# Token MLP of a clustered mixer: residual rows turned by DMA in 16-bit halves, the first products of both batches ahead of the second products

## The chip, the cores and the metric

The kernel runs on one core of a Trainium2 chip. TensorE multiplies 128x128 tiles (PE in the profile, PEld its weight loads), VectorE (DVE), ScalarE (ACT) and GpSimd (POOL) do the elementwise work, and SyncE (SP) issues all DMAs of this kernel on one queue. The engines run side by side and wait for each other on semaphores. The metric is the device time in microseconds; three runs of the kernel before had a median of 650.64 us.

## The reference

Three stages follow each other, all in 32-bit floats, with batch 2, 8 heads, 768 positions (S), head size 64 and model width 512:

```python
# 1. attention: each query sees the keys of its own cluster
mask = q_assign[:, :, :, None] == k_assign[:, :, None, :]
scores = where(mask, scale * q @ k.T, -1e9)
x = softmax(scores) @ v                  # (B, S, 512)
# 2. token MLP, then channel MLP
h = max(xt @ w_tok1, 0) @ w_tok2         # xt: x with positions last
u = x + h.transpose(0, 2, 1)
x = u + max(u @ w_ch1, 0) @ w_ch2
# 3. theta = x @ w_theta; x*cos, x*sin mixed over positions; a last MLP
```

The change is at the seam of the first stage and the token MLP: the sum u = x + h.

## The kernel before

Attention runs over eight pairs of heads (pairs 0 to 3 are batch 0, 4 to 7 batch 1), some 28 us each. For a pair, GpSimd splits raw q and k into a high and a low part (`split_qk`), SyncE copies the parts into stacked operands (`stack`) and brings the one-hot cluster rows in (`oh_in`), TensorE makes scores, turns the probabilities and multiplies by v, and VectorE writes the result to `x_tok`, positions on the partitions (`x_out`, counted by `s_x`, two to a pair). The pair in the middle is a hardware loop on each engine.

A product of 32-bit operands is three matmuls over high and low parts (`product`). The token MLP has two products for each batch. The first (`token_in`) contracts positions: x times w_tok1, in six tiles of 128 positions, into two PSUM banks. It needs x split: four tiles of batch 0 are split by GpSimd into `x_early`, the rest by ScalarE (`x_hi`) and VectorE (`x_lo`) into `x_s`. ScalarE and VectorE then take relu and its low part into `h_s`. The second product (`token_out`) makes eight tiles of h, with model width on the partitions and 384 positions along the row. VectorE adds x to each tile and writes `act_u`. For that sum x is needed with the model width on the partitions, while `x_tok` has positions there. The kernel before turns it on TensorE (`x_transposes`, 24 blocks of 128x128 for a batch); ScalarE copies the blocks from PSUM to `x_t`.

The order is written out by hand on each engine. On TensorE, before:

```python
x_transposes(0); token_out(0)
for t in range(NT): token_in(1, t)
x_transposes(1); token_out(1)
```

`x_s` and `h_s` hold one batch at a time. After the token MLP, `u_lo` and `u_hi` split u, and the channel MLP runs over four chunks of 384 positions. Its weights come through a `stage` buffer with two slots: SyncE loads slot n when the chunk two before has been split, GpSimd (w_ch1) or ScalarE and GpSimd (w_ch2) split them.

Later the same kernel already turns other rows by DMA: `split_halves` on GpSimd writes the upper and the lower 16 bits of 32-bit numbers apart, a DMA transpose on SyncE (`token_major`) turns both, and `join_halves` on GpSimd puts them together.

Of the kernel before, what the change touches and what calls it, by code (L numbers as in the profile page):

```python
# [23 lines left out]
P = 128  # L24
# [22 lines left out]
def clustered_mixer(nc, q, k, v, cent, tok1, tok2, ch1, ch2, theta_w, tok_r, tok_i, ch, out):  # L47
    with ExitStack() as ctx:
# [14 lines left out]
        halves = sb(ctx, "halves", [P, 2, DT, P], U16)  # L63
        halves_t = sb(ctx, "halves_t", [P, 2 * DT, P], U16)
# [9 lines left out]
        with ExitStack() as a:  # L74
            x_tok = sb(a, "x_tok", [P, NP * NT, P], F32)
            tok1_s = sb(a, "tok1_s", [P, 2, NT, 256], F32R)
            tok2_s = sb(a, "tok2_s", [P, 2, JT, S], F32R)
            with ExitStack() as a1:
# [110 lines left out]
        s_xt_pe = sem("s_xt_pe")  # L189
        s_xt = sem("s_xt")  # L190
# [83 lines left out]
        XT_BANK = (2, 3, 4, 5, 6, 7)  # L274
# [4 lines left out]
        def _(sp):  # L279
# [38 lines left out]

            def pair(p, first=False, last=False):
# [5 lines left out]
                stack(p + 1, 0)  # L325
                sp.wait_ge(s_pv, 4 * p + 2)
# [12 lines left out]
            with sp.Fori(1, NP - 2) as p:  # L339
                pair(p)  # L340
# [4 lines left out]

            def token_major(n):
# [3 lines left out]
                sp.dma_start_transpose(halves_t[:], halves[:].rearrange("p h d n -> p (h d n)")  # L350
                                       ).then_inc(s_halves_t, 16)

            for n in range(W_CH1[3], W_R[0]):
                load_weights(n)
# [19 lines left out]
        def _(pool):  # L374
# [56 lines left out]

            def pair(p, first=False, scaled=True, last=False, weights=()):
# [19 lines left out]
            with pool.Fori(1, NP - 2) as p:  # L452
                pair(p)
# [19 lines left out]
            def split_halves(n):  # L473
# [4 lines left out]
                pool.tensor_copy(halves[:], act_u[:, chunk * CH:(chunk + 1) * CH].bitcast(U16).rearrange(  # L478
                    "p (d n h) -> p h d n", d=DT, h=2)[:, :, :, i * P:(i + 1) * P]).then_inc(s_halves, 1)

            def join_halves(n):
                pool.wait_ge(s_halves_t, 16 * (n + 1))
                if n >= NT:
                    pool.wait_ge(s_z32, n - NT + 1)
                pool.tensor_copy(x2_tok[:, n % NT, :].bitcast(U16).rearrange("p (c h) -> p h c", h=2),
                                 halves_t[:].rearrange("p (h d) c -> p h (d c)", h=2)).then_inc(s_x2_tok, 1)
# [29 lines left out]
        def _(pe):  # L516
# [197 lines left out]
            def token_in(b, t):  # L714
# [5 lines left out]
                if t == 0:  # L720
                    arrived(pe, W_TOK1)
                    pe.wait_ge(s_exp, NG - 1)
                    if b:
                        pe.wait_ge(s_h, JT * b)
                xs = [x_early[:, t, i, :].rearrange("p (h c) -> p h c", h=4) if early else
                      x_s[:, i, :].rearrange("p (h t c) -> p h t c", h=4, t=NT)[:, :, t, :] for i in range(2)]
                for j in range(JT):
                    ws = [tok1_s[:, i, t, j * P:(j + 1) * P] for i in range(2)]
                    mm = product(ps[:, j, :].rearrange("p (h c) -> p h c", h=4), ws[0], ws[1], xs[0], xs[1],
# [3 lines left out]

            def x_transposes(b):
                for i in range(2 * DT):
                    half, d = i // DT, i % DT
                    n = 2 * DT * b + i
                    if i >= len(XT_BANK):
                        pe.wait_ge(s_xt, n - len(XT_BANK) + 1)
                    elif b:  # L740
                        pe.wait_ge(s_u, 2 * DT * b)
                        pe.wait_ge(s_xt, 2 * DT * b)
                    elif i == 2:
                        pe.wait_ge(s_pt[0], NG)
                    elif i == 3:
                        pe.wait_ge(s_pt[1], NG)
                    elif i == 4:
                        pe.wait_ge(s_x, 2 * NP)
                    elif i == 5:
                        pe.wait_ge(s_oh_rows, NP)  # L750
                    for t in range(HT):
                        mm = pe.transpose(ps[:, XT_BANK[i % len(XT_BANK)], t * P:(t + 1) * P],  # L752
                                          x_tok[:, (4 * b + d) * NT + half * HT + t, :], ident[:])
                    mm.then_inc(s_xt_pe, 1)
# [740 lines left out]
```

## Time and profile before

| | |
|---|---|
| median of three runs | 650.64 us (649.74 to 651.31) |
| profiled execution | 650.38 us |
| its span, first to last instruction | 648.4 us |
| TensorE busy | 642.1 us (99%), mean granted clock 0.994 |
| VectorE busy | 346.9 us (54%) |
| ScalarE busy | 291.4 us (45%) |
| GpSimd busy | 189.7 us (29%) |
| 16 DMA engines, SyncE's queue | 30.0% of the span |

A busy engine in the table is an average over the stages: attention loads all engines, the channel MLP nearly TensorE alone. TensorE's busy time is modelled, since matmuls are pipelined, so a stretch is measured from the start of one block to the start of the next. An L with a number is the line in the kernel; many operations stand in helpers (L519 to L521 are the three matmuls of `product`, L898 is ScalarE's `copy`, L271 and L390 GpSimd's low and high part of a split). A row of the timeline gives start and length in us; in brackets stands the engine's idle time before it and what ended it.

### The profile page before, as it was taken

The numbers are of one execution on the slowest core, as the hardware profiler recorded it, in microseconds if no ns is written. First come the engines' busy times: TensorE is split into PE (matmuls) and PEld (weight loads), VectorE is DVE, ScalarE is ACT, GpSimd is POOL, SyncE is SP. The second block draws the span as 40 slices with busy tenths as digits, with TensorE's granted clock in tenths as the row PEclk, the third lists the DMA queues.
The fourth block names the chain that finished last, engine by engine and source line by source line (L and its number), as shares of the span: only waits on it lengthen the run. The fifth ranks groups of instructions, "written<-read, shape, count | busy, mean of one in ns | idle before, by whom it ended". The sixth has DMA issues, their size and how long they took to land.

```text
span 648.4 us, 10699 instructions
## 1 busy us (share of the span) xinstructions
PE 642.1 (99%) x3914; PEld 571.3 (88%) x3914; DVE 346.9 (54%) x562; ACT 291.4 (45%) x527; POOL 189.7 (29%) x115
## 2 busy tenths in 40 slices
PE   8999999999999999999999999999999999999998
PEld 7767767776777769999999999999999999999997
DVE  5778787787888765343032022222398556651142
ACT  5777777776767754434013013112657245510010
POOL 5673315142247353044021022200374510060000
PEclk8999999999999999999999999999999999999999
DMA  6486654756456411013010010100732120000022
GB/s 222 98 206 179 158 120 124 177 112 158 85 146 130 151 51 50 0 54 110 1 32 17 1 32 16 49 1 0 163 115 16 33 82 0 2 1 1 3 95 97
DMA packets 30798, 50.04 MB, mean 77 GB/s; under 512 B 15824, under 2 KB 19920, under 8 KB 30768
## 3 DMA queue, kind: packets, MB, share of 16 engines
q1 hardware_dynamic: 30768, 49.62, 30.0%
q8 instruction: 21, 0.34, 0.2%
q14 instruction: 9, 0.07, 0.0%
HBM read 24.15 MB, written 3.15 MB: 42 GB/s over the span
## 4 chain that ended last, share of the span: by engine, by line
PE 93%; DVE 4%; ACT 2%; issue 1%; DMA 1%; POOL 0%; POOLq 0%; DVEq 0%
PE ps L521 19%; PE ps L519 19%; PE ps L520 19%; PE ps L576 10%; PE ps L594 10%; PE ps L564 6%; PE ps L565 5%; DVE turn L1410 1%; PE ps L602 1%; PE ps L752 1%; PE ps L540 1%; DMA stage<-tok_r_dram 1%; PE ps L555 1%; PE ps L691 1%; ACT tok_r_s L898 0%
## 5 line engine op out<-in xcount | busy, mean ns | idle before, releaser
L933 ACT ACTIVATE prob<-ps,neg_max 128x768 f32<-128x768 f32 x96 | 86.5, 901 | 35.7 <-DVE neg_max L1234 35.6
L1234 DVE TENSOR_REDUCE neg_max<-ps 128x1 f32<-128x768 f32 x96 | 90.5, 949 | 13.8 <-PE ps L565 12.9
L1056 ACT ACTIVATE g_s<-ps 128x384 fp32r<-128x384 f32 x48 | 23.6, 492 | 139.4 <-PE ps L521 139.4
L521 PE MATMUL ps<-u_s,ch_s 128*128 128x384 f32 (+1 forms) x256 | 85.5, 334 | 0.0
L519 PE MATMUL ps<-u_s,ch_s 128*128 128x384 f32 (+1 forms) x256 | 85.5, 334 | 0.0
L520 PE MATMUL ps<-u_s,ch_s 128*128 128x384 f32 (+1 forms) x256 | 85.5, 334 | 0.0
L576 PE MATMUL ps<-ident,prob 128*128 128x128 f32 x576 | 84.0, 275 | 0.2 <-DVE pt L1244 0.2
L576 PEld LDWEIGHTS ps<-ident,prob 128*128 128x128 f32 x576 | 67.9, 141 | 15.7 <-ACT prob L933 6.0
L564 PE MATMUL ps<-ka,qa 128*128 128x384 f32 x192 | 74.4, 388 | 0.0
L595 PE MATMUL ps<-pt,v_s 128*64 128x384 f32 x192 | 68.8, 494 | 0.0
L594 PE MATMUL ps<-pt,v_s 128*64 128x384 f32 x192 | 68.7, 494 | 0.0
L1372 DVE TENSOR_TENSOR act_u<-ps,act_u 128x384 f32<-128x384 f32 (+1 forms) x32 | 16.9, 555 | 93.6 <-PE ps L521 93.6
L1367 DVE SCALAR_TENSOR_TENSOR g_s<-ps,g_s 128x384 fp32r<-128x384 f32 x48 | 26.8, 557 | 73.3 <-ACT g_s L1056 73.3
L565 PE MATMUL ps<-kb,qb 80*128 80x384 f32 x192 | 65.6, 342 | 0.0
L521 PE MATMUL ps<-g_s,ch_s 128*128 128x384 f32 x192 | 64.2, 334 | 0.0
L519 PE MATMUL ps<-g_s,ch_s 128*128 128x384 f32 x192 | 64.2, 334 | 0.0
L520 PE MATMUL ps<-g_s,ch_s 128*128 128x384 f32 x192 | 64.2, 334 | 0.0
L1244 DVE COPY pt<-ps 128x384 f32<-128x384 f32 x96 | 52.2, 543 | 18.5 <-PE ps L576 18.4
L898 ACT ACTIVATE pt<-ps 128x384 f32<-128x384 f32 x96 | 46.9, 489 | 18.2 <-PE ps L576 17.0
L594 PEld LDWEIGHTS ps<-pt,v_s 128*64 128x64 f32 x192 | 23.7, 136 | 28.8 <-issue 27.1
L519 PEld LDWEIGHTS ps<-u_s,ch_s 128*128 128x128 f32 x256 | 48.0, 188 | 0.0
L520 PEld LDWEIGHTS ps<-u_s,ch_s 128*128 128x128 f32 x256 | 48.0, 188 | 0.0
(162 smaller groups left out, 1327.9 us busy)
## 6 DMA issues: line engine op xcount, KB each, us to landing
stage<-ch_dram SPq DMA_DIRECT2D x9, 768.0 KB, 4.7
qa<-pair_s SPq DMA_DIRECT2D x30, 192.0 KB, 3.0
ka<-pair_s SPq DMA_DIRECT2D x30, 192.0 KB, 4.0
raw<-q_dram SPq DMA_DIRECT2D x8, 384.0 KB, 3.1
raw<-k_dram SPq DMA_DIRECT2D x8, 384.0 KB, 4.5
v_s<-v_dram SPq DMA_DIRECT2D x16, 192.0 KB, 2.4
out_dram<-act_u SPq DMA_DIRECT2D x16, 192.0 KB, 1.9
qb<-pair_s SPq DMA_DIRECT2D x15, 192.0 KB, 3.4
```

What stands on the lines that cost most here:

```text
L519: pe.matmul(o, a_lo, b_hi, start=start, stop=False)
L520: pe.matmul(o, a_hi, b_lo, start=False, stop=False)
L521: return pe.matmul(o, a_hi, b_hi, start=False, stop=stop)
L564: pe.matmul(o, qa[:, j, t * P:(t + 1) * P], ka[:, j, keys], start=True, stop=False)
L565: mm = pe.matmul(o, qb[0:D + C, j, t * P:(t + 1) * P], kb[0:D + C, j, keys], start=False, stop=True)
L576: mm = pe.transpose(ps[:, 4 + u, i * P:(i + 1) * P], prob[:, s % 2, (HT * u + i) * P:(HT * u + i + 1) * P], ident[:])
L594: pe.matmul(ps[0:D, 6, 0:HS], v_s[:, j, t, :], pt[:, half, t, :], start=(t == 0), stop=(t == NT - 2))
L595: mm = pe.matmul(ps[D:P, 6, 0:HS], v_s[:, j, t + 1, :], pt[:, half, t + 1, :], start=(t == 0), stop=(t == NT - 2))
L898: return act.activation(o, i, ACT.Copy)
L933: act.activation(prob[:, s % 2, :].rearrange("p (c k) -> p c k", c=2), ps[:, 2 * (s % 2):2 * (s % 2) + 2, 0:HS], ACT.Exp, bias=neg_max[:, ...
L1234: dve.tensor_reduce(neg_max[:, s % 12:s % 12 + 1], ps[:, slot:slot + 2, 0:HS], AX.XY, ALU.max, negate=True).then_inc(s_max, 1)
L1244: dve.tensor_copy(pt[:, q_half, HT:NT, t * P:(t + 1) * P], ps[:, 5, 0:HS].rearrange("p (k q) -> p k q", k=HT)).then_inc(s_pt[1], 1)
```

## The change

`x_transposes`, its copies on ScalarE and the semaphores of both are gone. In their place each pair of `x_tok` (768 positions by 128) is turned in three steps: `split_x` on GpSimd writes upper and lower 16-bit halves of the pair's 768 numbers a partition apart, `turn_x` on SyncE is one DMA transpose of 12 blocks, and `join_x` on GpSimd puts the halves together, for batch 0 into `x_t` (which has room of its own now), for batch 1 into the half of `act_u` that the sum will overwrite in place. The buffers are slots of `x2_tok`, not in use yet, and `turning`, which was `halves` and `halves_t`.

Pairs 0 to 3 are split, turned and joined during attention, one pair behind, and pair 4 is split and turned there (`split_x` and `join_x` behind `split_qk`, `turn_x` behind the first `stack`). Pairs 5 and 6 are split and turned when GpSimd has done `x_early`. Before it splits pair 7, GpSimd waits for all low parts of batch 1 (`s_xs`); then come the last split of w_ch1 and the joins of pairs 4 to 7. On SyncE the last w_ch1 load now stands behind the turns of pairs 5 and 6.

TensorE does both first products, batch 1's into two other PSUM banks, and then both second products. ScalarE and VectorE split batch 1 before the relu of batch 0, the first three tiles ahead of the end of pair 7. `h_s` holds both batches. The loops over middle pairs are written out on SyncE and GpSimd.

```diff
-        halves = sb(ctx, "halves", [P, 2, DT, P], U16)
-        halves_t = sb(ctx, "halves_t", [P, 2 * DT, P], U16)
+        turning = sb(ctx, "turning", [P, 2 * 2 * DT * P], U16)
+        halves = turning[:, 0:2 * DT * P].rearrange("p (h d n) -> p h d n", h=2, d=DT)
+        halves_t = turning[:, 2 * DT * P:].rearrange("p (b c) -> p b c", c=P)
...
-                h_s = sb(a2, "h_s", [P, 2, JT, DM], F32R)
-                x_t = sb(a2, "x_t", [P, 2, DT, HS], F32)
+                h_s = sb(a2, "h_s", [P, B, 2, JT, DM], F32R)
...
-        XT_BANK = (2, 3, 4, 5, 6, 7)
+        slots = [x2_tok.reshape([P, NT * DM])[:, i * S:(i + 1) * S].bitcast(U16) for i in range(4)]
+        X_HALVES = (3, 3, 3, 3, 3, 0, 3, 0)
+        X_TURNED = {5: 2, 6: 1}
+        X_SEM = (0, 0, 0, 0, 0, 1, 0, 1)
+        X_LANDED = (16, 32, 48, 64, 80, 16, 96, 32)
+
+        def x_turned(p):
+            to = slots[X_TURNED[p]] if p in X_TURNED else turning[:, 0:2 * S]
+            return to.rearrange("p (b q) -> p b q", q=P)
...
+            def turn_x(p):
+                sp.wait_ge(s_x_halves, p + 1)
+                if 0 < p <= DT:
+                    sp.wait_ge(s_x_rows, p)
+                if p == NP - 1:
+                    sp.wait_ge(s_x_rows, DT + 1)
+                sp.dma_start_transpose(x_turned(p), slots[X_HALVES[p]]).then_inc(s_x_halves_t[X_SEM[p]], 16)
...
                 stack(p + 1, 0)
+                if 0 < p <= DT + 1:
+                    turn_x(p - 1)
                 sp.wait_ge(s_pv, 4 * p + 2)
                 load_v(p + 1, 0)
...
             load_weights(W_CH1[2])
-
+            turn_x(5)
+            turn_x(6)
+            load_weights(W_CH1[3])
+            turn_x(7)
...
+            def split_x(p):
+                pool.wait_ge(s_x, 2 * p + 2)
+                if p and p != DT + 1:
+                    user = p - 1 if p <= DT else p - 2
+                    pool.wait_ge(s_x_halves_t[X_SEM[user]], X_LANDED[user])
+                pool.tensor_copy(slots[X_HALVES[p]].rearrange("p (h t c) -> p h t c", h=2, t=NT),
+                                 x_tok[:, p * NT:(p + 1) * NT, :].bitcast(U16).rearrange("p t (c h) -> p h t c", h=2)
+                                 ).then_inc(s_x_halves, 1)
+
+            def join_x(p):
+                pool.wait_ge(s_x_halves_t[X_SEM[p]], X_LANDED[p])
+                if p < DT:
+                    rows = x_t[:].bitcast(U16).rearrange("p s d (n h) -> p s d n h", h=2)
+                else:
+                    rows = act_u[:, 2 * CH:4 * CH].bitcast(U16).rearrange("p (s d n h) -> p s d n h", s=2, d=DT, h=2)
+                if p == DT:
+                    pool.wait_ge(s_h_pe, JT)
+                    pool.wait_ge(s_x, 2 * NP)
+                pool.tensor_copy(rows[:, :, p % DT, :, :].rearrange("p s n h -> p h s n"),
+                                 x_turned(p).rearrange("p (h s t) c -> p h s (t c)", h=2, s=2)).then_inc(s_x_rows, 1)
...
+                elif p <= DT:
+                    split_x(p - 1)
+                    join_x(p - 1)
+                elif p == DT + 1:
+                    split_x(DT)
...
-            pool.wait_ge(s_x, 2 * NP)
+            split_x(DT + 1)
+            split_x(DT + 2)
+            pool.wait_ge(s_xs, 2 * NT - EARLY)
+            split_x(DT + 3)
             split_weights(W_CH1[3])
+            for p in range(DT, NP):
+                join_x(p)
             pool.wait_ge(s_u_pe, 2 * DT * B)
-            pool.wait_ge(s_xt, 2 * DT * B)
...
-                    pe.wait_ge(s_exp, NG - 1)
-                    if b:
-                        pe.wait_ge(s_h, JT * b)
+                    pe.wait_ge(s_exp, NG - 1 + b)
...
+                    mm = product(ps[:, JT * b + j, :].rearrange("p (h c) -> p h c", h=4), ws[0], ws[1], xs[0], xs[1],
...
-            x_transposes(0)
-            token_out(0)
             for t in range(NT):
                 token_in(1, t)
-            x_transposes(1)
-            token_out(1)
+            for b in range(B):
+                token_out(b)
...
+            x_hi(0, EARLY + 1)
+            o_odd_out(4 * NP - 1)
+            for t in range(NT):
+                if t == 0:
+                    act.wait_ge(s_x, 2 * NP - 1)
+                if t == HT:
+                    act.wait_ge(s_x, 2 * NP)
+                if t == EARLY:
+                    act.wait_ge(s_h_pe, JT)
+                x_hi(1, t)
...
+            for t in range(HT):
+                x_lo(1, t)
...
+            for n in range(2 * DT * B):
+                dve.wait_ge(s_u_pe, n + 1)
+                dve.wait_ge(s_x_rows, DT * (n // (2 * DT)) + n % DT + 1)
+                tile = act_u[:, n * HS:(n + 1) * HS]
+                dve.tensor_tensor(tile, ps[:, 4 + n % 4, 0:HS], tile if n >= 2 * DT else x_t[:, n // DT, n % DT, :],
+                                  ALU.add).then_inc(s_u, 1)
+                if n == 2 * DT + 3:
+                    u_lo(0, 1)
```

TensorE, between the first product of batch 0 (L519, out of `x_s`) and the second (out of `h_s`), before, with the first product of batch 1 as the last row:

```order
L519 MATMUL ps<-x_s,tok_s 128x512
L520 MATMUL ps<-x_s,tok_s 128x512
L521 MATMUL ps<-x_s,tok_s 128x512
L752 MATMUL ps<-ident,x_tok 128x128 x6
L752 MATMUL ps<-ident,x_tok 128x128 [waits s_pt0]
...
L519 MATMUL ps<-tok_s,h_s 128x384 [waits s_xt,s_h,w_split1]
...
L519 MATMUL ps<-x_s,tok_s 128x512 [waits s_exp,s_h,w_split0,s_xs]
```

And now, where L573 to L575 are the same three matmuls:

```order
L573 MATMUL ps<-x_s,tok_s 128x512
L574 MATMUL ps<-x_s,tok_s 128x512
L575 MATMUL ps<-x_s,tok_s 128x512
L573 MATMUL ps<-x_s,tok_s 128x512 [waits s_exp,w_split0,s_xs]
...
L573 MATMUL ps<-x_s,tok_s 128x512 [waits s_xs]
...
L573 MATMUL ps<-tok_s,h_s 128x384 [waits s_pt0,s_h,w_split1]
...
L573 MATMUL ps<-tok_s,h_s 128x384 [waits s_u,s_h,w_split1]
```

The transposes (L752) are gone, batch 1's first product stands directly behind batch 0's, and the wait for `s_h` that stood ahead of it went to the second products.

GpSimd, from the last tile of `x_early` to the first w_ch2 split (ch_s is the weights' tensor, shared by name with w_ch1's), before:

```order
L390 TENSOR_TENSOR x_early<-x_tok,one 128x512
L465 TENSOR_TENSOR x_early<-x_tok,x_early 128x512 [waits s_x_early]
L390 TENSOR_TENSOR ch_s<-stage,one 128x1536 [waits s_stage1,s_x]
L271 TENSOR_TENSOR ch_s<-stage,ch_s 128x1536 [waits w_split5]
L271 TENSOR_TENSOR ch_s<-stage,ch_s 128x3x512 [waits w_split6,s_xt,s_u_pe]
```

And now (L461 is `split_x`, L474 `join_x`; x_tok is also the name under which `x2_tok`'s slots go):

```order
L515 TENSOR_TENSOR x_early<-x_tok,x_early 128x512 [waits s_x_early]
L461 COPY x_tok<-x_tok 128x1536 [waits s_x]
L461 COPY x_tok<-x_tok 128x1536 [waits s_x_halves_t0,s_x]
L461 COPY x_tok<-x_tok 128x1536 [waits s_x_halves_t1,s_x,s_xs]
L414 TENSOR_TENSOR ch_s<-stage,one 128x1536 [waits s_stage1]
L273 TENSOR_TENSOR ch_s<-stage,ch_s 128x1536 [waits w_split5]
L474 COPY act_u<-turning 128x2x2x384 [waits s_x,s_h_pe,s_x_halves_t0]
L474 COPY act_u<-x_tok 128x2x2x384 [waits s_x_halves_t1]
L474 COPY act_u<-x_tok 128x2x2x384 [waits s_x_halves_t0]
L474 COPY act_u<-turning 128x2x2x384 [waits s_x_halves_t1]
L273 TENSOR_TENSOR ch_s<-stage,ch_s 128x3x512 [waits w_split6,s_u_pe]
```

Three splits and four joins came in; the third split and all behind it stand behind the wait for `s_xs`, and the last w_ch1 split (w_split5) no longer waits for `s_x`.

SyncE in the middle of a pair, from the last stack copy of the first head to its one-hot rows, before, inside the loop:

```order
L299 DMA kb<-pair_s 64x768
...
L290 ISA [waits s_pv]
L290 DMA v_s<-v_dram 128x384
...
L305 DMA qb<-oh_rows 16x768 [waits s_oh_rows]
L305 DMA kb<-oh_rows 16x768
```

And now, written out:

```order
L310 DMA kb<-pair_s 64x768
L336 DMA_TRANSPOSE turning<-x_tok 128x12x128 [waits s_x_rows,s_x_halves]
L301 DMA v_s<-v_dram 128x384 [waits s_pv]
L316 DMA qb<-oh_rows 16x768 [waits s_oh_rows]
L316 DMA kb<-oh_rows 16x768
```

One transpose came in between the stack copy and the load of v, in pairs 1 to 5.

## Rows read from the trace of the kernel before

**Rows 1.** Chain of waits by time: start us, us, engine, tensor, line

```profile
248.59 2.62 PE ps L752 x24
267.74 2.62 PE ps L752 x24
...
463.53 0.70 DVE turn L1410
...
471.18 2.26 DVE turn L1410
```

**Rows 2.** TensorE by time: start us, us, line, operation, out<-in, shapes, count

```profile
248.42 2.78 PE L752 MATMUL ps<-ident,x_tok 128*128 128x128 f32 x24
250.96 0.43 PE L519 MATMUL ps<-tok_s,h_s 128*128 128x384 f32 x1
...
259.37 0.39 PE L519 MATMUL ps<-x_s,tok_s 128*128 128x512 f32 x1
...
267.58 2.78 PE L752 MATMUL ps<-ident,x_tok 128*128 128x128 f32 x24
270.12 0.42 PE L519 MATMUL ps<-tok_s,h_s 128*128 128x384 f32 x1
...
278.55 0.33 PE L519 MATMUL ps<-u_s,ch_s 128*128 128x384 f32 x1
```

**Rows 3.** GpSimd in order of time

```profile
127.69 1.47 POOL L400 TENSOR_TENSOR raw<-raw,scale 128x768 f32<-128x768 f32 x1 [16.49 <-DMA raw<-k_dram]
...
235.22 1.27 POOL L465 TENSOR_TENSOR x_early<-x_tok,x_early 128x512 fp32r<-128x512 f32 x1
247.87 2.75 POOL L390 TENSOR_TENSOR ch_s<-stage,one 128x1536 fp32r<-128x1536 f32 x1 [11.37 <-DVE x_tok L1261]
250.69 3.50 POOL L271 TENSOR_TENSOR ch_s<-stage,ch_s 128x1536 fp32r<-128x1536 f32 x1
```

**Rows 4.** SyncE's DMA queue in order of time, the pair from 104.6

```profile
114.70 0.96 SPq L299 DMA_DIRECT2D kb<-pair_s  x1
119.92 0.34 SPq L290 DMA_DIRECT2D v_s<-v_dram  x1
...
121.84 0.58 SPq L305 DMA_DIRECT2D kb<-oh_rows  x1
```

**Rows 5.** ScalarE in order of time, with [idle before <-releaser]

```profile
247.94 1.28 ACT L1038 ACTIVATE h_s<-ps 128x512 fp32r<-128x512 f32 x2 [3.50 <-PE ps L521]
...
252.08 3.30 ACT L898 ACTIVATE x_s<-x_tok 128x512 fp32r<-128x512 f32 x6
```

**Rows 6.** VectorE in order of time, token stage

```profile
252.29 0.56 DVE L1356 TENSOR_TENSOR act_u<-ps,x_t 128x384 f32<-128x384 f32 x1 [2.35 <-ACT x_t L898]
...
254.85 0.68 DVE L1271 TENSOR_TENSOR x_s<-x_tok,x_s 128x512 fp32r<-128x512 f32 x1
...
275.06 1.75 DVE L1339 TENSOR_TENSOR u_s<-act_u,u_s 128x1536 fp32r<-128x1536 f32 x1
```

**Rows 7.** Tensor halves_t, three rows: duration ns min/median/max; landing us

```profile
L350 SPq DMA_TRANSPOSE halves_t<-halves x12: 1232/1232/1390, 330.5 to 519.8; - x12
L485 POOL COPY x_tok<-halves_t x12: 1338/1354/1811, 334.7 to 522.9; 128x1024 uint16<-128x1024 uint16 x12
...
DMA to landing us min/median/max: 3.0/3.1/7.4
```

**Rows 8.** Tensor halves: GpSimd's split, duration ns min/median/max

```profile
L478 POOL COPY halves<-act_u x12: 1037/1041/2104, 329.4 to 517.4; 128x1024 uint16<-128x1024 uint16 x12
```

**Rows 9.** Stretch 118 to 120: busy us by engine, clock, DMA share, GB/s

```profile
118.00:120.00 2.00, 2.00 (x18) 0.90 (x15) 1.71 (x3) 0.99 (x2) 0.00 (x0) 1.00 0.10 20
```

**Rows 10.** Tensor oh_rows in 119 to 126: DMA to landing

```profile
DMA to landing us min/median/max: 2.1/2.1/2.2
```

**Rows 11.** TensorE at the next pair's first score matmul

```profile
124.93 0.42 PE L564 MATMUL ps<-ka,qa 128*128 128x384 f32 x1
```

**Rows 12.** GpSimd beside the VectorE row at 471.18 of the chain

```profile
469.36 3.51 POOL L271 TENSOR_TENSOR tok_r_s<-stage,tok_r_s 128x1536 fp32r<-128x1536 f32 x1 [8.94 <-ACT tok_r_s L898]
```

More of the change, by code:

```diff
@@ L77, in clustered_mixer @@
             tok2_s = sb(a, "tok2_s", [P, 2, JT, S], F32R)
+            x_t = sb(a, "x_t", [P, 2, DT, HS], F32)
             with ExitStack() as a1:
@@ L338, in _ @@
             load_weights(W_CH1[1])
-            with sp.Fori(1, NP - 2) as p:
+            for p in range(1, NP - 2):
                 pair(p)
@@ L349, in token_major @@
                     sp.wait_ge(s_x2_tok, n)
-                sp.dma_start_transpose(halves_t[:], halves[:].rearrange("p h d n -> p (h d n)")
+                sp.dma_start_transpose(halves_t, turning[:, 0:2 * DT * P]
                                        ).then_inc(s_halves_t, 16)
-            for n in range(W_CH1[3], W_R[0]):
+            for n in range(W_CH2[0], W_R[0]):
                 load_weights(n)
@@ L451, in _ @@
             pair(0, first=True, weights=W_TOK2)
-            with pool.Fori(1, NP - 2) as p:
+            for p in range(1, NP - 2):
                 pair(p)
@@ L732, in token_in @@
                         mm.then_inc(s_h_pe, 1)
[L734 to L754, printed above, removed]
             def token_out(b):
@@ L761, in token_out @@
                     n = 2 * DT * b + i
-                    if i < 4:
-                        pe.wait_ge(s_xt, 2 * DT * b + i + 3)
+                    if n >= 4:
+                        pe.wait_ge(s_u, n - 3)
+                    elif i == 0:
+                        pe.wait_ge(s_pt[0], NG)
+                    elif i == 1:
+                        pe.wait_ge(s_pt[1], NG)
+                    elif i == 2:
+                        pe.wait_ge(s_x, 2 * NP)
                     else:
-                        pe.wait_ge(s_u, n - 3)
+                        pe.wait_ge(s_oh_rows, NP)
                     for j in range(JT):
-                        mm = product(ps[:, 4 + i % 4, 0:HS], h_s[:, 0, j, d * P:(d + 1) * P],
-                                     h_s[:, 1, j, d * P:(d + 1) * P], tok2_s[:, 0, j, half * HS:(half + 1) * HS],
+                        mm = product(ps[:, 4 + i % 4, 0:HS], h_s[:, b, 0, j, d * P:(d + 1) * P],
+                                     h_s[:, b, 1, j, d * P:(d + 1) * P], tok2_s[:, 0, j, half * HS:(half + 1) * HS],
                                      tok2_s[:, 1, j, half * HS:(half + 1) * HS], j == 0, j == JT - 1)
@@ L1023, in weights_hi @@
                 copy(chunks[n][0], stage_ap(n)).then_inc(w_split[n], 1)
[L1026 to L1035 removed]
+            x_hi(0, EARLY + 1)
[8 more added lines that the diff above has]
+                x_hi(1, t)
+            for b in range(B):
                 for j in range(JT):
                     act.wait_ge(s_h_pe, JT * b + j + 1)
[L1038 to L1043 removed]
+                    act.activation(h_s[:, b, 0, j, :], ps[:, JT * b + j, :], ACT.Relu).then_inc(s_h_hi, 1)
             def u_hi(c, slot):
@@ L1345, in _ @@
             head_sum(NP - 1, 1, 1)
+            for t in range(HT):
+                x_lo(1, t)
             x_out(NP - 1, 1)
+            for t in range(HT, NT):
+                x_lo(1, t)
             for b in range(B):
@@ L1349, in _ @@
                     dve.wait_ge(s_h_hi, JT * b + j + 1)
-                    dve.scalar_tensor_tensor(h_s[:, 1, j, :], ps[:, j, :], 0.0, h_s[:, 0, j, :], ALU.max,
+                    dve.scalar_tensor_tensor(h_s[:, b, 1, j, :], ps[:, JT * b + j, :], 0.0, h_s[:, b, 0, j, :], ALU.max,
                                              ALU.subtract).then_inc(s_h, 1)
-                for i in range(2 * DT):
-                    dve.wait_ge(s_u_pe, 2 * DT * b + i + 1)
-                    dve.wait_ge(s_xt, 2 * DT * b + i + 1)
-                    n = 2 * DT * b + i
-                    dve.tensor_tensor(act_u[:, n * HS:(n + 1) * HS], ps[:, 4 + i % 4, 0:HS],
-                                      x_t[:, i // DT, i % DT, :], ALU.add).then_inc(s_u, 1)
-                    if b == 0 and i >= 2:
-                        x_lo(1, i - 2)
-                    if b == 1 and i == 3:
-                        u_lo(0, 1)
+            for n in range(2 * DT * B):
[6 more added lines that the diff above has]
+                    u_lo(0, 1)
             def g_lo(c):
```

26 lines of the change are left out of this document (5 added, 21 removed).

## The prediction

> **What bounds the kernel now.** I read three views in this order. The chain of waits comes first, because an edit pays only where the chain passes. In the token stage the chain lies on TensorE, and the two blocks of 24 residual transposes (L752) are themselves pieces of it [rows 1]. Second, TensorE by time [rows 2]: from the first transpose at 248.42 to the first matmul of the channel MLP at 278.55 the blocks follow each other with no hole. The reader is to see five lengths there, as differences of starts: transposes of batch 0, 250.96 - 248.42 = 2.54; second product of batch 0, 259.37 - 250.96 = 8.41; first product of batch 1, 267.58 - 259.37 = 8.21; transposes of batch 1, 270.12 - 267.58 = 2.54; second product of batch 1, 278.55 - 270.12 = 8.43 us. Third, the queues that get new work: GpSimd waits 16.49 us in a middle pair for the next raw loads [rows 3], and SyncE's queue has holes in each pair [rows 4].
>
> **The change: what goes.** 48 transposes, 2 x 2.54 = 5.08 us of a TensorE that waits for nothing. With them go 16 copies to x_t on ScalarE, which lie beside TensorE and are worth nothing by themselves. After the edit the stage is 8.21 + 8.41 + 8.43 = 25.05 us, so on the clock of before: first product of batch 1 from 248.42, second products from 256.63 and 265.04, channel MLP from 273.47 instead of 278.55. That holds if four new waits are met.
>
> **First wait: the split of batch 1 before its first product.** ScalarE makes six high parts at 3.30 / 6 = 0.55 us [rows 5], VectorE six low parts at 0.68 [rows 6]. ScalarE is idle for 3.50 us up to 247.94 [rows 5], and three high parts (1.65) need only half of the last pair, so they go there, ready before 248.42. The fourth needs the end of x_tok, at 247.8 by what GpSimd's L390 waited for (247.87) [rows 3]: high at 248.4, low at 249.1, wanted by the fourth of six tiles at 248.42 + 3 x 8.21 / 6 = 252.53. The last two need the first product of batch 0 out of the way (about 248.6), are high by 249.7 and low by 250.4, wanted at 255.27. The two relu (1.28 [rows 5]) now come behind them, by 251.0, wanted at 256.63. Cost 0. If ScalarE didn't go ahead and all six began at 247.8, the first would be low at 247.8 + 0.55 + 0.68 = 249.03: 0.6 us late, my upper bound.
>
> **Second wait: the residual rows of pairs 0 to 4, beside attention.** A GpSimd split took 1.04 us and a join 1.35, a turn 1.23 to issue on SyncE and 3.1 to land [rows 7, 8], for 1024 elements of 16 bits a partition. The new ones have 1536; this shape is not in the trace. From below each costs as the row has it, from above 1.5 times the row's slowest. I take 1.5 times the median, the nearest rows in kind: 1.56, 2.03, 1.85 and 4.65 us. In the pair of [rows 4] GpSimd is free from 127.69 - 16.49 = 111.20: split until 112.8. SyncE ends its stack copies at 115.66 and issues the turn until 117.5; its next instruction, load_v, doesn't go before 119.92, so no queue is held. The turn's packets fall where the DMA engines are 0.10 busy [rows 9]. It lands at 120.3, the join ends at 122.3, and the scaling of q behind it goes at 127.69 anyway. What comes next on the DMA rings is the one-hot rows: issued at 121.84, landing 2.2 later at 124.04 [rows 4, 10], wanted by the next pair's first score at 124.93 [rows 11]. So 0.9 us is the cover in each of five pairs. Cost 0. From above, landing 1.5 x 7.4 = 11.1 breaks it (third rival).
>
> **Third wait: the residual rows of batch 1.** GpSimd ends x_early at 235.22 + 1.27 = 236.49 [rows 3], then splits two pairs until 239.6, while their turns queue on SyncE ahead of the last w_ch1 load. Then it stands at the new wait for the low parts of batch 1, until 250.4. Queued behind it on GpSimd: the last split (252.0), the split of w_ch1, 254.19 - 247.87 = 6.32 us [rows 3] (258.3, wanted at 273.47), and the joins of pairs 4 to 6 (260.3, 262.3, 264.4). SyncE issues the last turn after the first of these joins, since they share a buffer; it lands at 260.3 + 4.65 = 265.0 and its join ends at 267.0. The first w_ch2 loads stand behind that turn on SyncE, but their first reader, ScalarE, comes only after the last residual add, near 274. Batch 1's fourth residual add wants the last join when its product ends, 265.04 + 4 x 8.43 / 8 = 269.26. Behind it VectorE runs the low part of u (1.75), and the add takes 0.56 [rows 6]; TensorE stops only if this ends after 273.47, so the join may end at 273.47 - 1.75 - 0.56 = 271.16. Cover 4.1 us, cost 0. The slow ends: split 1.5 x 2.10 = 3.16, join 1.5 x 1.81 = 2.72, landing 11.1. Then 250.4 + 3.16 + 6.32 + 2.72 = 262.6 for the first join, 273.7 for the landing, 276.4 for the last join: 5.2 us late. With the slow copies and a landing of 7.4 it ends at 272.7, 1.6 late.
>
> **The hold itself.** Where VectorE and GpSimd work on SBUF at once, the trace shows a price: the same VectorE instruction (L1410) took 0.70 us at 463.53 and 2.26 at 471.18 [rows 1], when GpSimd was at a 3.51 us subtraction from 469.36 on [rows 12]. The six low parts read two SBUF tensors too. Held back, GpSimd's last split meets none of the last three, and the first three fall behind its second split (239.6); so the hold takes this price away and costs only the delay counted above. The residual adds, one operand in PSUM, took 0.56 at 252.29 while GpSimd ran its 3.50 us subtraction from 250.69 [rows 3, 6], so the joins don't slow them. The Trainium skill (SBUF — State Buffer, "Who interferes with whom") says that a VectorE instruction with two SBUF inputs is held by a GpSimd one that reads SBUF for all of it; the 2.26 agrees. By that rule the low part of u could meet a late join and lose one join, 2.03, inside the 4.1 of cover.
>
> **The sum.** -5.08 and four times 0. Below it I allow 0.2 for the two switches that go (the first matmul after each block took 0.43 and 0.42 against 0.33 [rows 2]). The profiled execution took 650.38 us with a span of 648.4; it becomes 645.3 with a span of 643.3. The median of the runs shown, 650.64, is 0.26 higher, so I say 645.6. What follows the stage is paced by the same products, weights among it, and moves as one.
>
> **Rivals.** *The last rows come somewhat late*: slow copies and 7.4 to land, TensorE waits 1.6 us before the channel MLP, 647.2. For it: the one slow landing and the slow copies are in the trace; against it: in this stage VectorE reads PSUM mostly, so GpSimd's copies should stay near the median. *No gain*: with the landing at 11.1 too the wait is 5.2 us and the time 650.8; the transposes' time is turned into a wait for rows. Against it: that landing needs a full ring, and at 260 little is queued. *Slower*: the turns in pairs 1 to 5 hold up the one-hot rows, which follow on the same rings. With 11.1 to land, a turn issued at 115.66 is done at 126.76, the rows can't land before it, and the score wanted at 124.93 waits 1.83 us, five times: 9.2, so 645.56 + 9.2 = 654.8. It decides from a landing of 115.66 + L = 124.93 + 5.08 / 5, L = 10.3 us. For it: a copy from the stack is still under way when the turn is issued; against: the rings are nearly empty from 118 on [rows 9], and 10.3 is over three times the median.
>
> The Trainium skill (DMA: Bandwidth & Descriptors, "Queues, rings and completion order") has descriptors taken in ring order on each engine, which is what this rival needs; no row here shows rows behind a turn. Another page (VectorE: DVE Perf Modes, "Rules for kernel authors") speaks against the change as such: turn 128 x 128 on TensorE if PSUM will do. The rows agree on length: 2.54 / 24 = 0.106 us a block of 32 bits on TensorE, 3.1 / 8 = 0.39 a block of 16 bits by DMA. By that rule alone eight turns would be 8 x 4.65 = 37 us more; it is right only where someone waits for them, so it has no chance beyond the rivals'.
>
> **How the numbers follow.** Forecast 0.74, the late rows at 647.2 0.09, no gain 0.08, slower 0.09. A measurement of this kernel tells 0.2%, 1.3 us, from no change: faster 0.74 + 0.09 = 0.83, same 0.08, slower 0.09. The forecast's own range is 644.6 to 646.6 (0.2 and 0.6 from the bounds, the rest from the spread of the runs, 649.74 to 651.31). Low 644.4 allows that spread in full; high 649.2 takes in the late rows and part of the way to no gain, and leaves out some 0.17.
>
> **What would show it.** Right: no L752 work; the first product of batch 1 directly behind batch 0's; the channel MLP some 25.1 us after it; the last join ending before VectorE's twelfth add, which waits for TensorE; the pair's period unchanged. Wrong: VectorE's adds waiting for GpSimd, TensorE waiting for u or, in pairs 1 to 5, at the first score for a DMA.

## The result and the profile after

Four executions of the changed kernel had a median of 644.01 us (643.48 to 644.24), four of the kernel before on the same chip, the three shown ahead and one more, 650.19 (649.53 to 651.31): a ratio of 0.9902, 95% interval 0.9885 to 0.9919. The forecast was 645.6, its range 644.4 to 649.2; the measured time lies 0.4 us below that range. The profiled execution took 644.24 us, its span is 642.5.

The page of the changed kernel: busy us of the engines, then the DMA queue (packets, MB, share), then the chain by engine.

```profile
PE 636.0 (99%) x3866; PEld 565.0 (88%) x3866; DVE 348.6 (54%) x562; ACT 285.4 (44%) x511; POOL 214.2 (33%) x131
...
q1 hardware_dynamic: 43312, 52.77, 32.9%
...
PE 92%; DVE 4%; ACT 2%; issue 1%; DMA 1%; POOL 0%; POOLq 0%; DVEq 0%
```

TensorE has 48 instructions and 6.1 us less, GpSimd 16 instructions and 24.5 us more, and TensorE still carries the chain.

TensorE by time in the changed kernel (start, us, line, operation): first product of batch 1, second product of batch 0, channel MLP. These answer to [rows 2].

```profile
247.68 0.39 PE L573 MATMUL ps<-x_s,tok_s 128*128 128x512 f32 x1
...
255.85 0.33 PE L573 MATMUL ps<-tok_s,h_s 128*128 128x384 f32 x1
...
272.51 0.33 PE L573 MATMUL ps<-u_s,ch_s 128*128 128x384 f32 x1
```

No L752 work is left, and no idle time in brackets stands in the stretch. From the end of batch 0's first product to the channel MLP it is 272.51 - 247.68 = 24.83 us, where [rows 2] have 278.55 - 248.42 = 30.13: 5.30 us less. The stretch also begins 0.74 us earlier than before, and that is not from this stage (below). From the channel MLP to the end of the span it is 642.5 - 272.51 = 369.99 us, before 648.4 - 278.55 = 369.85: what follows moved as one, as forecast.

GpSimd and then VectorE of the changed kernel in the same stretch, with [idle before <-releaser].

```profile
235.47 2.87 POOL L461 COPY x_tok<-x_tok 128x1536 uint16<-128x1536 uint16 x2
249.90 1.47 POOL L461 COPY x_tok<-x_tok 128x1536 uint16<-128x1536 uint16 x1 [11.56 <-DVE x_s L1300]
251.33 2.75 POOL L414 TENSOR_TENSOR ch_s<-stage,one 128x1536 fp32r<-128x1536 f32 x1
254.15 3.52 POOL L273 TENSOR_TENSOR ch_s<-stage,ch_s 128x1536 fp32r<-128x1536 f32 x1
...
263.33 1.95 POOL L474 COPY act_u<-turning 128x1536 uint16<-128x1536 uint16 x1
```

```profile
247.73 2.10 DVE L1300 TENSOR_TENSOR x_s<-x_tok,x_s 128x512 fp32r<-128x512 f32 x3 [0.70 <-ACT x_s L931]
...
268.55 0.56 DVE L1389 TENSOR_TENSOR act_u<-ps,act_u 128x384 f32<-128x384 f32 x1 [0.48 <-PE ps L575]
```

The hold is the 11.56 us ahead of 249.90, ended by VectorE's low parts (L1300, 0.70 us each). The last join ends at 265.28. The twelfth residual add, the first that needs the last rows, begins 3.3 us later and waits for TensorE, not for GpSimd.

The pair of [rows 4] in the changed kernel: SyncE's queue, then the turned rows (`turning`: duration ns min/median/max; landing us), then TensorE at the next pair's first score; to be held against [rows 4, 7, 8, 10, 11].

```profile
115.06 2.54 SPq L336 DMA_TRANSPOSE turning<-x_tok  x1
119.00 0.34 SPq L301 DMA_DIRECT2D v_s<-v_dram  x1
...
121.06 0.59 SPq L316 DMA_DIRECT2D kb<-oh_rows  x1
```

```profile
L336 SPq DMA_TRANSPOSE turning<-x_tok x6: 1440/2548/2665, 59.4 to 259.6; - x6
L474 POOL COPY x_t<-turning x4: 1920/1922/1940, 65.9 to 148.1; 128x1536 uint16<-128x1536 uint16 x4
...
DMA to landing us min/median/max: 3.7/5.0/6.4
```

```profile
124.14 0.42 PE L618 MATMUL ps<-ka,qa 128*128 128x384 f32 x1
```

The turn is issued by 117.60 and SyncE then stands until 119.00, 1.40 us. The first score waits for no DMA, and the pair's period is 27.97 us, before 27.99.

The 0.74 us come from the first 16 us of the span. Stretches of 2 us, before and then after: length, busy us (and instructions) of PE, PEld, DVE, ACT and POOL, granted clock, DMA share, GB/s.

```profile
10.00:12.00 2.00, 1.51 (x13) 1.09 (x11) 1.85 (x6) 0.68 (x2) 1.92 (x3) 0.50 0.98 409
12.00:14.00 2.00, 1.73 (x17) 1.74 (x18) 0.21 (x1) 0.99 (x3) 2.00 (x2) 0.50 0.07 29
14.00:16.00 2.00, 2.00 (x11) 2.00 (x9) 0.00 (x0) 0.94 (x1) 2.00 (x2) 0.50 0.03 8
```

```profile
10.00:12.00 2.00, 1.62 (x17) 1.19 (x14) 1.83 (x7) 0.80 (x2) 1.92 (x3) 0.65 0.94 390
12.00:14.00 2.00, 1.65 (x16) 1.66 (x17) 0.29 (x1) 0.95 (x2) 2.00 (x2) 0.50 0.04 16
14.00:16.00 2.00, 2.00 (x20) 1.84 (x18) 0.79 (x1) 1.00 (x2) 2.00 (x2) 1.00 0.04 8
```

Both kernels do the same here. In the profiled execution of before, TensorE ran the first scores (14 to 16) at 0.50, the 1.2 GHz level; in that of after at 1.00, 2.4 GHz, and 20 of its instructions fell in the stretch instead of 11. The question for the experiments was therefore whether this start belongs to the change or to the execution.

### The profile page after: what moved, and what is told of

Its sections match the earlier page's. It is cut to its first block, busy times and chain, and to the rows that moved or that the text cites. A ratio compares the mean times of both kernels' runs of the same rounds, so it can differ in the third digit from the quotient of the medians.

```text
span 642.5 us, 10502 instructions
## 1 busy us (share of the span) xinstructions
PE 636.0 (99%) x3866; PEld 565.0 (88%) x3866; DVE 348.6 (54%) x562; ACT 285.4 (44%) x511; POOL 214.2 (33%) x131
## 4 chain that ended last, share of the span: by engine, by line
PE 92%; DVE 4%; ACT 2%; issue 1%; DMA 1%; POOL 0%; POOLq 0%; DVEq 0%
PE ps L573 19%; PE ps L575 19%; PE ps L574 19%; PE ps L630 10%; PE ps L648 10%; PE ps L618 6%; PE ps L619 5%; DVE turn L1441 1%; PE ps L656 1%; PE ps L594 1%; DMA stage<-tok_r_dram 1%; PE ps L609 1%; DVE neg_max L1263 0%; ACT tok_r_s L931 0%; PE ps L745 0%
## 5 line engine op out<-in xcount | busy, mean ns | idle before, releaser
L575 PE MATMUL ps<-u_s,ch_s 128*128 128x384 f32 (+1 forms) x256 | 85.5, 334 | 0.0
L573 PE MATMUL ps<-u_s,ch_s 128*128 128x384 f32 (+1 forms) x256 | 85.5, 334 | 0.0
L575 PE MATMUL ps<-g_s,ch_s 128*128 128x384 f32 x192 | 64.2, 334 | 0.0
L573 PE MATMUL ps<-g_s,ch_s 128*128 128x384 f32 x192 | 64.2, 334 | 0.0
L573 PEld LDWEIGHTS ps<-u_s,ch_s 128*128 128x128 f32 x256 | 48.0, 188 | 0.0
```

The source lines that it names most:

```text
L573: pe.matmul(o, a_lo, b_hi, start=start, stop=False)
L575: return pe.matmul(o, a_hi, b_hi, start=False, stop=stop)
```

## Experiments

**Before and after once more, with the loops written out, and with the transposes put back.** The first two are the kernels as they are. The third is the kernel before with the loops over middle pairs written out, on SyncE (shown) and on GpSimd, as the changed kernel has them:

```diff
-            with sp.Fori(1, NP - 2) as p:
+            for p in range(1, NP - 2):
```

The fourth is the changed kernel, with 24 transposes ahead of each second product, on TensorE alone, into a PSUM bank that nobody reads:

```diff
             for b in range(B):
+                turn_again(b)
                 token_out(b)
```

> The kernel before, unchanged, to see how its time goes with TensorE's granted clock at the start. Theory 1 (the part of the gain beyond 5.1 us is TensorE's clock at the first eight score matmuls, which differs from execution to execution): the runs lie on steps of some 0.8 us, each with its clock (0.994, 0.997, 1.000); runs of the two kernels at the same clock are 5.1 us apart, so before at 0.997 has a span near 647.4 and at 1.000 near 646.8. Theory 2 (the written-out loops move the start, or save 0.8 us, in every execution): all runs at 0.994 and 648.2 to 648.6, none at 0.997 or above. Theory 3 (the transposes cost 5.9 instead of 5.1): clock and time are unrelated.

> The kernel after, unchanged, beside before_again on one chip. Theory 1: clocks spread over the same values as before_again's, the median gain 5.1 plus or minus one step of 0.8, the gain at equal clock 5.0 to 5.2. Theory 2: all clocks at 0.997 or above, gain 5.9 to 6.2. Theory 3: gain 5.9 at equal clock.

> The kernel before with nothing changed but the middle-pair loops of SyncE and GpSimd written out. Theory 1: no difference at equal clock (within 0.2 us), and the same spread of clocks as before. Theory 2: 0.8 us faster than before, at clocks of 0.997 or more. Theory 3: no difference.

> The kernel after with 24 transposes of 128x128 ahead of each second product again, on TensorE alone, into a PSUM bank that nobody reads. Theories 1 and 2: 5.1 us slower than after at equal clock (2 x 2.54), that is, at the time of before less the start. Theory 3: 5.9 slower. If the order of the products had a gain of its own, less than 5.1 would come back.

Measured: before 650.28 us (ratio 1.0000, 0.9991 to 1.0009), after 645.01 (0.9925, 0.9911 to 0.9938), loops written out 650.28 (1.0001, 0.9991 to 1.0011), transposes put back 650.10 (0.9999, 0.9989 to 1.0008).

The spans are not scattered around one value, they lie on steps, each with its mean granted clock. Of 62 executions of the kernel before, in this and the later comparisons, 22 have a span of 647.2 to 647.7 us (19 at a clock of 0.997, 3 at 1.000), 29 of 648.2 to 648.8 (0.994 or 0.995) and 11 of 649.1 to 649.5 (1.000). None lies between. Of 14 of the changed kernel 8 have 641.7 to 642.5, 4 have 643.1 to 643.2, and 2 have 643.9 to 644.1, at like clocks but for two at 1.000 on the lowest. The medians of the steps differ by 647.5 - 642.15 = 5.35, 648.4 - 643.15 = 5.25 and 649.3 - 644.0 = 5.3 us.

So the written-out loops are worth nothing: the theory that they quicken the start falls. With the transposes back, the span is on the steps of before (647.1 to 649.4, 5.1 to 5.4 us above after at equal step): the removal is worth the 5.3 us and no more, and the theory of a larger saving falls too. The theory of the steps holds, but not its clocks: it had 1.000 on the lowest step alone, and all of the dearest have it ("The start", below). What the first comparison showed beyond the 5.3 is the step: all four executions of after lay on its lowest, of the four of before two by their times (649.53 and 649.74), the others higher.

**The hold taken away.** GpSimd splits the last pair without waiting for VectorE's low parts:

```diff
-            pool.wait_ge(s_xs, 2 * NT - EARLY)
             split_x(DT + 3)
```

> The kernel after without GpSimd's wait for the low parts of batch 1. GpSimd splits the last pair as soon as x_tok is whole (247.0 in the trace of after) and goes on with the weights and the joins, so the last join ends some 2.9 us earlier than 265.28. Theory A (the hold spares VectorE a held port): the last three low parts, 0.68 to 0.70 each in after, take up to 2.2 each beside GpSimd's copies, end near 254.5 and not 249.8, and TensorE, which wants them at 251.8, 253.1 and 254.5, loses 0 to 1 us. Theory B (no price): the low parts keep 0.7 and the time stays within 0.2 us at equal clock.

Measured: 646.16 us (0.9940, 0.9924 to 0.9957); at a clock of 0.995 its span is 644.8 and 645.2, with the hold 643.1 and 643.2. VectorE, TensorE and GpSimd of this kernel:

```profile
248.28 8.41 DVE L1299 TENSOR_TENSOR x_s<-x_tok,x_s 128x512 fp32r<-128x512 f32 x3 [0.70 <-ACT x_s L930]
```

```profile
256.75 0.50 PE L572 MATMUL ps<-x_s,tok_s 128*128 128x512 f32 x1 [1.55 <-DVE x_s L1299]
```

```profile
249.07 3.19 POOL L414 TENSOR_TENSOR ch_s<-stage,one 128x1536 fp32r<-128x1536 f32 x1
252.34 3.81 POOL L273 TENSOR_TENSOR ch_s<-stage,ch_s 128x1536 fp32r<-128x1536 f32 x1
```

The last three low parts take 8.41 / 3 = 2.80 us in the mean instead of 0.70. One by one they are 1.37, 3.23 and 3.96: the first lies beside the row split (until 249.11), the other two beside the two instructions of the w_ch1 split, and end some 0.5 us behind them, at 252.8 and 256.7. Those themselves grew from 2.75 and 3.52 to 3.19 and 3.81. The last tile of the first product waits 1.55 us for them. Beside another execution of the same start, the channel MLP begins at 274.90 instead of 273.05. So the hold is worth 1.8 us, more than the 0 to 1 of theory A, and by the three lengths most of that is the split of w_ch1 (the two rows of GpSimd), which stands behind the held row split and is held with it. The rule of the Trainium skill that the prediction named (SBUF — State Buffer, "Who interferes with whom") agrees with the 3.23 and 3.96.

**Each join of batch 1 done twice.**

```diff
+                if p >= DT:
+                    pool.tensor_copy(to, of).then_inc(s_twice, 1)
+                    pool.wait_ge(s_twice, p - DT + 1)
                 pool.tensor_copy(to, of).then_inc(s_x_rows, 1)
```

> The kernel after with each of the four joins of batch 1 made twice in a row on GpSimd (same values; batch 0's joins once). Prediction's cover: the last join may end at 270.4 on the clock of after without a loss and ended at 265.28; four more joins of 1.95 bring it to about 273.6, so TensorE waits some 3.2 us for the low part of u before the channel MLP and the kernel is 3.2 us slower than after at equal clock. Rival (the joins are clear of the path for longer than read): no change. Rival (the cover was used up already): 7.8 us slower.

Measured: 649.26 us (0.9980, 0.9968 to 0.9992), 5.1 above the 644.14 that all executions of the changed kernel have as their median, where 3.2 were expected. VectorE, TensorE, and stretches of 2 us (the clock is the third number from the right):

```profile
270.90 0.56 DVE L1394 TENSOR_TENSOR act_u<-ps,act_u 128x384 f32<-128x384 f32 x1 [2.35 <-POOL act_u L480]
274.70 0.56 DVE L1394 TENSOR_TENSOR act_u<-ps,act_u 128x384 f32<-128x384 f32 x1 [3.24 <-POOL act_u L480]
```

```profile
275.32 0.44 PE L578 MATMUL ps<-tok_s,h_s 128*128 128x384 f32 x1 [2.16 <-DVE act_u L1394]
...
276.98 0.44 PE L578 MATMUL ps<-u_s,ch_s 128*128 128x384 f32 x1 [0.35 <-DVE u_s L1373]
```

```profile
276.00:278.00 2.00, 1.65 (x8) 1.33 (x7) 2.00 (x4) 0.00 (x0) 0.00 (x0) 0.84 0.00 0
278.00:280.00 2.00, 2.00 (x8) 2.00 (x7) 2.00 (x3) 1.18 (x1) 0.00 (x0) 0.50 0.00 0
280.00:282.00 2.00, 2.00 (x11) 2.00 (x11) 1.00 (x2) 0.80 (x2) 1.55 (x1) 0.81 0.00 0
```

Here the cover is gone and the wait is the one that the prediction priced: adds wait for GpSimd, TensorE for a PSUM bank and then for u. The channel MLP begins at 276.98; a profiled execution of the changed kernel has 273.05 with a start 0.98 us earlier, so the wait costs 276.98 - 273.05 - 0.98 = 2.95, near the 3.2 that were expected. What was not expected comes behind it: after a stall of 2.16 us TensorE's granted clock fell to 0.50, and from the channel MLP to the end it took another 1.4 us (of the 5.3 by which the spans differ, 648.4 against 643.1). A late join would have been dearer than the prediction's rivals had it.

**More turns of pairs 0 to 4.** One or two more turns of the same rows, ahead of the real one, into slots that nobody reads (here two; the other kernel has `range(1)`):

```diff
+                if p <= DT:
...
+                    for i in range(2):
+                        sp.dma_start_transpose(slots[1 + i].rearrange("p (b q) -> p b q", q=P), slots[X_HALVES[p]]).then_inc(s_again, 16)
                 sp.dma_start_transpose(x_turned(p), slots[X_HALVES[p]]).then_inc(s_x_halves_t[X_SEM[p]], 16)
```

> The kernel after with three turns instead of one in each of pairs 1 to 5, the two added ones first and into rows of x2_tok that nobody reads. In after a turn took 2.5 us to issue and 5.0 to land, and the one-hot rows behind it lost nothing. With three, SyncE is held until about 122.7 in the pair with scores at 124.14, where load_v went at 119.0, and the rows can't land before about 126: TensorE waits some 2 us in each of five pairs, 8 to 11 us slower. If the rows don't queue behind turns: 0 to 3 us.

> One more turn of the same rows ahead of the real one in pairs 0 to 4 (its result goes where nobody reads it). With two more, four first scores waited for the one-hot rows, 6.0 us in all and 2.8 at most, and the span was 10 us longer. An issue takes about 2.4 us. Theory A (cover of about 1 us at the first score): one extra turn moves the rows by 2.4, so the first score waits some 1.5 us in each of four pairs, 6 us, and up to 3 more from a lower granted clock behind each stall: 648 to 652 us. Theory B (SyncE has slack for one issue, 2.4 us, since v and the one-hot rows wait there for others): no wait, 643.5 to 645.7 us.

Measured: with two more 655.79 us (1.0106, 1.0065 to 1.0148), 11.7 above the same 644.14, with one more 646.50 (0.9951, 0.9937 to 0.9966). Two more turns: SyncE's queue, TensorE at two first scores, and the granted clock (0.50) behind a stall of 1.58 us that ended at 130.74.

```profile
119.96 4.84 SPq L343 DMA_TRANSPOSE x_tok<-x_tok  x2
124.84 1.80 SPq L344 DMA_TRANSPOSE turning<-x_tok  x1
126.69 0.98 SPq L302 DMA_DIRECT2D v_s<-v_dram  x1
...
128.32 0.59 SPq L317 DMA_DIRECT2D kb<-oh_rows  x1
```

```profile
70.68 0.68 PE L626 MATMUL ps<-ka,qa 128*128 128x384 f32 x1 [2.76 <-DMA kb<-oh_rows]
...
191.26 0.44 PE L626 MATMUL ps<-ka,qa 128*128 128x384 f32 x1 [2.05 <-DMA kb<-oh_rows]
```

```profile
132.00:134.00 2.00, 2.00 (x10) 2.00 (x9) 1.18 (x2) 1.25 (x3) 0.00 (x0) 0.50 1.00 275
```

One more turn: the first of four such waits.

```profile
69.03 0.44 PE L626 MATMUL ps<-ka,qa 128*128 128x384 f32 x1 [0.72 <-DMA kb<-oh_rows]
```

The slower rival's place is real: the one-hot rows are what comes late. Two things make them late. They are issued later, since each turn occupies SyncE for 1.8 to 2.9 us, and they land later: behind the turns of these five pairs 2.1 to 2.3 us after their issue in the changed kernel, 2.3 to 2.9 with two more turns, 2.3 to 4.1 with one more. With two more the issue is the larger part: ahead of the wait of 2.76 the last rows went out 0.2 us before the score wanted them (67.72 and 67.92), in the changed kernel 3.1 (65.11 and 68.20).

With one more turn the four waits were 0.72, 0.17, 0.23 and 0.16, 1.3 us instead of the 6 of theory A and the none of theory B. One more issue of 2.2 us is nearly covered: SyncE stands 1.40 us ahead of v and another 1.13 ahead of the one-hot rows (119.34 to 120.47), beside the 0.9 of the prediction at the score. The longest of the four waits is from the landing, as the rival had it: the last rows went out at 65.18, in the changed kernel at 65.11, and the rows landed after 3.7 and 4.1 us instead of 2.2 and 2.3. From start to start these four scores come 0.97, 0.37, 0.48 and 0.37 us later than in the changed kernel, 2.2 in all: each loses 0.20 to 0.25 more than its bracket, which counts from the modelled end of the matmul before. That is about what the span lost at a clock of 0.997: 644.3 and 644.7, without the added turn 642.2.

**The start.** Idle transposes (TensorE makes some at the start in all these kernels, and nobody reads them) between the first similarity products, and more of them ahead of the first scores (`after_warm`), the same again beside the changed kernel (`after_warm_2`, `after_third`), and half as many (`warm_half`):

```diff
+                    if t < NT - 1:
+                        idle_work(1)
...
-                idle_work(5 if side else 10)
+                idle_work(16)
...
-            idle_work(14)
+            idle_work(18)
```

> The kernel after with more idle transposes on TensorE in the first 14 us: one between the blocks of the first similarities and 16, 16 and 18 instead of 10, 5 and 14 in the waits behind them. Theory 1 (the steps are the granted clock around the first scores): if these keep the engine from falling to 1.2 GHz, all runs lie at the lowest step, span 641.7 at clock 1.000, about 1 us under after's median. If the clock falls all the same: the same three steps as after, or later by the added work.

> The changed kernel once more, beside the three below on one chip. Theory A (the gain is 5.1 to 5.3 us at equal start, and the time of an execution then depends on a start that falls on one of several steps, 641.7 to 643.9 us of span so far): the median lies between 643.5 and 645.7 us, and each span on one of those steps, within 0.2. Theory B (the executions scatter around one value): spans fill the stretch between 641.5 and 644 evenly.

> The kernel with extra idle transposes ahead of the first scores once more (it ran at spans of 641.7, 641.7, 641.7, 642.1 and, once, 645.4). If its executions have their own steps (TensorE quick from the start: 641.7 to 642.1; TensorE slow until about 13.9 us, where the 32 idle transposes stand in the way of the one-hot rows: 645.4), then spans fall on these alone and the median is 643.5 us, some 1 us below the changed kernel's; if the four low executions were chance, the median is that of the changed kernel or above it.

> Half as many idle transposes between the first similarity products, and 12, 8 and 16 of them behind (10, 5 and 14 in the changed kernel). If the price of the slow start is the transposes that stand in the way, its slow executions are at 643 to 644 of span instead of 645.4, and the quick ones at 641.7 to 642.5. If the clock then falls again ahead of the first scores, the spans are those of the changed kernel, 641.7 to 643.9.

Measured: 643.52 us (0.9903, 0.9887 to 0.9920); on the last chip after 643.97 (0.9912, 0.9897 to 0.9928), warm 643.56 (0.9899, 0.9884 to 0.9914), half 643.92 (0.9912, 0.9896 to 0.9928). The warm kernel's spans are 641.7 to 642.1 in eight of ten executions, at a clock of 0.999 or 1.000, and 645.3 and 645.4 in the other two: its own two steps, as expected, and the step of 643.1 is gone. With half as many the spans are 641.8, 642.1, 642.1, 643.6 (0.995) and 644.2: neither theory fits them all, and the clock still fell in one execution. The dear step of the warm kernel, TensorE by time:

```profile
12.35 1.89 PE L747 MATMUL ps<-identb 128*128 128x128 bf16 x16
14.04 0.83 PE L611 MATMUL ps<-identb,onehot 128*128 128x128 bf16 x6
...
15.94 1.17 PE L747 MATMUL ps<-identb 128*128 128x128 bf16 x18
```

Sixteen idle transposes took 1.89 us, 0.118 each, and stood in the way of the one-hot transposes (at 14.04; the changed kernel's profile has them at 10.50); from 15.94 on one took 0.065. The quick executions of this kernel were not profiled.

A start as late as the dearest step's was profiled without these transposes too, in the kernel that does the joins twice. Ten idle transposes in the changed kernel's lowest step, in its middle one (`after_again`), and there, with the first score behind:

```profile
9.60 0.72 PE L745 MATMUL ps<-identb 128*128 128x128 bf16 x10
```

```profile
9.66 1.25 PE L745 MATMUL ps<-identb 128*128 128x128 bf16 x10
```

```profile
11.76 1.25 PE L750 MATMUL ps<-identb 128*128 128x128 bf16 x10
...
15.82 0.41 PE L623 MATMUL ps<-ka,qa 128*128 128x384 f32 x1 [0.20 <-ACT kb L956]
```

The granted clock reads 1.00 beside the first row, 0.50 beside the second, and 1.00 beside the third, which is as slow as the second. In that execution the products ahead of them were slow as well, the first score came at 15.82 instead of 14.22, and the scores themselves were quick. In these profiles, then, the step goes with what TensorE runs at in the start: quick at the first scores (lowest), slow at some of them (middle), slow ahead of them and so late (dearest). That would be why the dearest step has a mean clock of 1.000; no execution of before or after themselves was profiled on it. What decides the start of an execution was not found. The warm kernel beats the changed one by 0.4 us where both ran side by side, which these intervals don't tell apart.

## Why the prediction was wrong

**The sum was right.** Forecast were 5.08 us of transposes and 0.2 for two switches, allowed for but not put in. At equal step the spans differ by 5.25 to 5.35, the stage by 5.30, and with the transposes put back the gain is gone. The four zeros held: TensorE waits nowhere in the stage, and at no first score of pairs 1 to 5 for a DMA.

**The waits came out as worked, with these sizes.** Split 1.47 (taken 1.56), join 1.92 to 1.95 (2.03), issue of a turn 1.44 alone and 2.55 behind the stack copies (1.85), landing 5.0, at most 6.4 (4.65). The hold ended at 249.90 (250.4), the last join at 265.28 (267.0; could end by 271.16); in the changed kernel the stage begins 0.74 earlier than on the prediction's clock. The issue behind the copies was taken 0.7 too short, at no cost, since SyncE stood for 1.40 more. The landing stayed far from the 10.3 of the slower rival. That rival priced the landing of a turn alone; the added turns showed that the issue on SyncE counts as well, and mostly so with two more: one more turn costs 1.3 us of waits, two 6.0.

**The hold** was said to take a price away and cost a delay that is covered. Taking it out showed that: 1.8 us, from low parts four times as long.

**The step that failed is the spread**: "The median of the runs shown, 650.64, is 0.26 higher, so I say 645.6", and below it "Low 644.4 allows that spread in full". Three executions of before were read as scatter around one value, with the lowest of them, 649.74, as its floor: 649.74 - 5.08 - 0.2 = 644.46. By their times they are one execution of each of three steps some 0.9 us apart (medians of the 62: 649.50, 650.38 and 651.38 us), set in the first 16 us.

All four executions of after fell on the lowest step. In the kernel before that step takes 649.3 to 649.8, in the median 649.50, so the floor was 0.24 too high. Another 0.2 lie outside the span, a term that the sum put at nothing without a word: the time beyond the span is in the median 1.8 us in every kernel with the change, the put-back one too, and 1.9 to 2.0 in those without, written-out loops or not. These two are the 0.4 by which the result misses the range. Against the sum it lies 645.56 - 644.01 = 1.55 us lower: 0.22 are what the stage gave beyond the 5.08, about what was allowed for the switches, 0.2 the time outside the span, and 1.1 the step, since 650.64 is a span of some 648.6, on the middle step, and the lowest is at 647.5. From the lowest step the same sum gives 649.50 - 5.30 - 0.2 = 644.0.

Where the median fell was luck in part: five more executions of the changed kernel have 645.01, inside the range, another five 643.97, below it. Over all 14 after has a median of 644.14, over 62 before 650.33: 6.2 us, of which 5.3 are the stage, 0.2 the time outside the span, and 0.7 the shares of the steps (8 of 14 on the lowest after, 22 of 62 before). Whether the change also shifts these shares, or 14 are too few, stays open; the put-back kernel, which keeps all else of the change, was on the lowest step in 2 of 11. What the 0.2 outside the span come from was not found.

## What to carry to other kernels

Where one engine has no hole, work taken off it can come back in full (here 5.3 us), if each new wait has a cover that is worked out in microseconds; a wait that keeps GpSimd off SBUF while VectorE makes what TensorE needs next can be worth more than it delays (here 1.8 us). Before a range is made from a few runs, look whether their spans and granted clocks fall in groups: here a start that is quick or slow made three steps some 0.9 us apart, and a median over three runs was then the choice of one of them.

## What the runs showed of the hardware beyond that

- The granted clock does not show all of the start: in the warm kernel it reads 1.00 where an idle transpose takes 0.118 us, and where it takes 0.065 too; ten of them at 1.25 us have a reading of 0.50 in one execution and of 1.00 in another.
- A DMA transpose within SBUF of 128 x 1536 numbers of 16 bits held SyncE's queue 1.44 us in the token stage with no other DMA near it and 2.5 to 2.7 behind the stack copies of attention; it landed 3.7 us after its issue there, 5.0 to 6.4 in attention.
- After the stall of 2.16 us in the token stage TensorE's clock fell to 0.50, after that of 2.76 that ended at 70.68 to 0.61 and 0.53 in the next two stretches of 2 us; after one of 1.58 at 130.74 to 0.50; after one of 2.05 at 191.26 it stayed at 1.00, as after the 1.55 without the hold. The length of a stall alone doesn't tell which.
